# Three edits to a three-stage transformer kernel: early list places by one transfer, the last output step's order of products, and the first pair's rows in two parts

## The chip, the cores and the metric

One core of one Trainium2 chip runs the whole program. The metric is the device time of one execution in microseconds. Engines are called TensorE (PE in the profile; its weight loads are PEld), VectorE (DVE), ScalarE (ACT), GpSimd (POOL) and SyncE (SP, which here only issues transfers).

## What is computed

Three stages, each on 2304 tokens of 512 numbers (4 batches of 576 tokens, 8 heads of 64):

```python
scores = scale * np.matmul(q, k.transpose(0, 1, 3, 2))
mask = block_i >= block_j            # blocks of 64 positions
attn = softmax(np.where(mask, scores, -1e9))
x = matmul(attn, v)                  # -> [2304, 512]

h = x @ w_in                         # 512 -> 2048
x = (h - np.tanh(h)) @ w_out         # 2048 -> 512

do_compute = x @ w_skip > 0
e_idx = np.argmax(x[do_compute] @ w_gate, axis=1)        # 8 experts
y[mask] = gate_w[mask] * (np.maximum(xc[mask] @ w1[e], 0) @ w2[e])
out[do_compute] = xc + y
```

## The kernel before, in words

Every engine has a program of its own, written out by hand, and the engines meet in semaphores; no scheduler moves anything. The order on an engine is the order in its block of the source.

**Attention** (0 to 195 us). The 32 heads are taken in 16 pairs. For each pair, `load_rows` (L399) brings the rows of queries and keys, 96 rows by 6 tiles for each head, 144 KB in pieces of 256 bytes. Pair 0's queries are issued by SyncE in `load_pair` (L414), its keys by ScalarE (L722, L723); all four transfers raise the same semaphore, `qk_in[0]`. Then SyncE issues pair 0's values (four transfers) and pair 1's rows (four). TensorE turns the rows into columns in `turn_keys` and `turn_queries` (L1277, L1282; both by `turn_rows_of`, L1269): first 384 positions, then the other 192 (`TURNED`), both into the same PSUM bank, `a_ps` for keys and `d_ps` for queries, whose second part overlaps the first (`TURN_AT`). ScalarE copies keys out to `kt` (`keys_out`, L687) and VectorE queries to `qt` (`queries_out`, L886). `score` then makes the score products (L1320) in four steps a pair, numbered 0 to 3; VectorE takes each step's maxima (L902), ScalarE the exponentials (L703). `o_few` and `o_many` are PSUM areas of other banks, which hold attention's results and are first used when pair 0 is weighed with its values.

**The two-matrix stage** (195 to 597 us). The tokens are taken in five chunks, 0 to 3 of 512 tokens and 4 of 256 (`each_chunk`, L386; chunks 1 and 2 are a loop). In a chunk, f runs over 16 tiles of the hidden 2048. Every matrix is split in a high and a low part, and each product is done as three (high by high, low by high, high by low). For each f TensorE does `hidden` (L1375: 12 products), ScalarE the tanh (L800), VectorE g (L1106), its high part g_hi (L1108) and its low part g_lo (L1110); `output` (L1390) adds tile f's 12 products into four accumulators, two steps later. It waits for both parts of g:

```python
pe.wait_ge(g_hi_done, FT * c + f + 1)
pe.wait_ge(g_lo_done, FT * c + f + 1)
```

At the end of a chunk `output(14)` and `output(15)` follow each other with no `hidden` between them. Then ScalarE copies the accumulators out. ScalarE and VectorE also split the next chunk's x (`split_x`), VectorE right behind the chunk's last g_lo.

**The routed stage** (597 to 792 us). Tokens are sorted into one list for each expert, in DRAM (`lists`, 8-byte entries of token and gate). When chunks 0 to 3 are listed, VectorE orders the experts by size (`order_experts`) and computes where the biggest expert's first three tiles stand in its list (`order_tiles`, L1076, in chunk 4 at f = 8). GpSimd reads these three places (`rec_early`, L604, three transfers, each after loading its own base number), then gathers the tokens' rows (`xg_first`, `xg_second`, `xg_third`, L607). All three gathers raise one semaphore, `early_xg`, and `turn_early` (L1501) waits for all of them. TensorE turns the first tile between `output(14)` and `output(15)` of chunk 4. Three early tiles and eleven others follow, two matrices each, while SyncE brings expert weights.

Of the kernel before, what the change touches and what calls it, by code (L numbers as in the profile page):

```python
# [16 lines left out]
F32 = mybir.dt.float32  # L17
# [7 lines left out]
P = 128  # L25


def routed_transformer_block(
# [27 lines left out]
    RT = P  # L56
# [133 lines left out]
    o_w, o_early, o_base = sb("o_w", [1, NE], F32), sb("o_early", [1, NE], F32), sb("o_base", [1, EARLY], F32)  # L190
    o_real, o_j = sb("o_real", [1, EARLY], F32), sb("o_j", [1, NTAB], F32)
    o_pm, o_pp, order = sb("o_pm", [1, NE, NE], F32), sb("o_pp", [1, NE, NE], F32), sb("order", [1, NE], I32)
    early_base, rec_early = sb("early_base", [1, EARLY], I32), sb("rec_early", [P, EARLY, 2], I32)
# [86 lines left out]
    with ctx:  # L280
# [26 lines left out]
        bank_zero, swap_ready, passed = sem("bank_zero"), sem("swap_ready"), sem("passed")  # L307
        qk_in, v_in = [sem("qk_in0"), sem("qk_in1")], [sem("v_in0"), sem("v_in1")]
# [30 lines left out]
        early_in, early_xg, early_zero = sem("early_in"), sem("early_xg"), sem("early_zero")  # L339
# [72 lines left out]
        def _(sp):  # L412

            def load_pair(u):  # L414
# [3 lines left out]
                for h in range(2):  # L418
                    load_rows(sp, q, q_rows, u, h)
                    if u > 0:  # L420
                        load_rows(sp, k, k_rows, u, h)
# [7 lines left out]
            load_pair(0)  # L429
# [77 lines left out]
        def _(pool):  # L507
# [90 lines left out]
            pool.wait_ge(rows_stored, 16 * NR * (NCH - 1))  # L598
            pool.memset(xg_early[EARLY - 1][:], 0.0).then_inc(early_zero, 1)
            pool.wait_ge(early_zero, EARLY)  # L600
            pool.wait_ge(early_ready, 1)
            for i in range(EARLY):
                at = number(pool, early_base[0:1, i:i + 1], SLOTS)
                pool.dma_start(rec_early[:, i, :], lists[bass.ds(at, P)]).then_inc(early_in, 16)  # L604
            pool.wait_ge(early_in, 16 * EARLY)
            for i in range(EARLY):
# [4 lines left out]
                ).then_inc(early_xg, 16)  # L611
# [70 lines left out]
        def _(act):  # L682
# [4 lines left out]
            def keys_out(u, n):  # L687
                act.wait_ge(act_full, A_TURN["k", u, n])
                high(kt[:, u % 2, TURNED[n]:TURNED[n + 1]],
                     a_ps[:, TURN_AT[n]:TURN_AT[n] + TURNED[n + 1] - TURNED[n]]).then_inc(act_free, 1)  # L690
# [31 lines left out]
            act.dma_start(k_rows[:, 0, :, 0:BLK], heads(k, 0)[0].rearrange("(t p) d -> p t d", p=QT)).then_inc(qk_in[0], 16)  # L722
            act.dma_start(k_rows[:, 0, :, BLK:P], heads(k, 0)[1].rearrange("(t p) d -> p t d", p=QT)).then_inc(qk_in[0], 16)  # L723
# [920 lines left out]
```

## Time and profile before

| what | value |
|---|---|
| median of 3 runs | 793.68 us (793.31 to 795.92) |
| the profiled execution's own time | 793.63 us |
| its span on the core | 791.9 us |
| granted TensorE clock, mean | 0.998 |
| TensorE busy | 774.8 us (98%) |
| VectorE, ScalarE, GpSimd busy | 501.6, 296.3, 252.0 us |
| bytes moved | 69.27 MB |

The span runs from the first to the last instruction of the core; the execution's own time is 1.7 us more. All times in the rows count from the start of the span. The ends of matrix products are modelled, so their starts are the safer numbers, and the distance from one start to the next shows the pace.

### The profile page before, as it was taken

What the parts mean: (1) busy time and instruction counts of PE and PEld (TensorE: products, weight loads), DVE (VectorE), ACT (ScalarE), POOL (GpSimd) and SP (SyncE); (2) the same over time, 40 slices, a digit from 0 to 9 for tenths busy, and PEclk for the clock granted to TensorE, in tenths of its full rate; (3) what the DMA queues carried; (4) which work ended last, traced back from release to release, by engine and by line L of the source; (5) the groups of instructions that cost most, each with busy time, mean ns of one, the idle gap of its engine ahead of it and who ended that gap; (6) DMA issues with size and microseconds to landing.
All of it is one profiled execution on the core that took longest, in us unless ns stands there. A gap on an engine that the chain in (4) does not pass through costs nothing.

```text
span 791.9 us, 14922 instructions
## 1 busy us (share of the span) xinstructions
PE 774.8 (98%) x4600; PEld 605.9 (77%) x4601; DVE 501.6 (63%) x1242; ACT 296.3 (37%) x738; POOL 252.0 (32%) x307
## 2 busy tenths in 40 slices
PE   5999999999999999999999999999999999999996
PEld 3565556555888888888888888888998888888885
DVE  4887888876543376665766566654558565666653
ACT  3676767675101121113011220112217264555642
POOL 4767677776870000002000200002131223333333
PEclk9999999999999999999999999999999999999999
DMA  8243454321337330001000010000172376655564
GB/s 183 75 99 92 103 118 113 87 72 36 109 78 2 53 122 0 1 1 54 0 0 0 0 54 1 0 1 1 54 192 88 123 241 203 201 211 193 178 212 148
DMA packets 88154, 69.27 MB, mean 87 GB/s; under 512 B 66962, under 2 KB 66962, under 8 KB 88104
## 3 DMA queue, kind: packets, MB, share of 16 engines
q1 hardware_dynamic: 83160, 62.93, 29.7%
q0 software_dynamic: 3760, 5.38, 2.1%
q8 instruction: 30, 0.49, 0.3%
q10 hardware_dynamic: 1184, 0.30, 0.2%
q14 instruction: 20, 0.16, 0.1%
HBM read 62.97 MB, written 8.84 MB: 91 GB/s over the span
## 4 chain that ended last, share of the span: by engine, by line
PE 73%; DMA 14%; issue 5%; DVE 3%; POOL 2%; POOLq 1%; SPq 0%; DVEq 0%
PE psum L1372 50%; DMA xg<-out_dram,rec_next 8%; PE psum L1320 7%; PE psum L1342 6%; PE psum L1291 6%; DMA out_dram<-y_rows,rec_now 4%; PE psum L1273 2%; DMA out_dram<-y_rows,rec_early 2%; POOL rec_next L629 1%; PE psum L1468 1%; DMA q_rows<-in_q_dram 1%; DVE neg_max L902 1%; DVE we L1219 1%; POOLq L395 0%; POOL probs L558 0%
## 5 line engine op out<-in xcount | busy, mean ns | idle before, releaser
L800 ACT ACTIVATE g<-psum 128x512 f32<-128x512 f32 (+1 forms) x80 | 44.5, 556 | 306.8 <-PE psum L1372 306.8
L1106 DVE TENSOR_TENSOR g<-psum,g 128x512 f32<-128x512 f32 (+1 forms) x80 | 51.0, 638 | 157.6 <-ACT g L800 157.4
L583 POOL DMA_INDIRECT lists<-rec,slot_i x18 | 19.2, 1069 | 331.5 <-DVE slot_i L1040 327.5
L558 POOL TENSOR_SCALAR probs<-probs,row_inv 128x384 f32<-128x384 f32 (+2 forms) x96 | 99.0, 1042 | 57.1 <-DVE row_inv L909 57.1
L1372 PE MATMUL psum<-x_hi,wi_hi 128*128 128x512 f32 x256 | 100.1, 391 | 0.0
L1372 PE MATMUL psum<-x_hi,wi_lo 128*128 128x512 f32 x256 | 99.7, 389 | 0.0
L1372 PE MATMUL psum<-x_lo,wi_hi 128*128 128x512 f32 (+1 forms) x256 | 99.6, 389 | 0.0
L703 ACT ACTIVATE probs<-psum,neg_max 128x576 f32<-128x576 f32 (+2 forms) x144 | 74.6, 526 | 34.4 <-DVE neg_max L902 33.0
L1136 DVE TENSOR_TENSOR we<-w_half,we x96 | 59.0, 685 | 33.3 <-ACT we L684 33.3
L1372 PE MATMUL psum<-wo_hi,g_hi 128*128 128x512 f32 x192 | 74.9, 390 | 0.1
L1372 PE MATMUL psum<-wo_lo,g_hi 128*128 128x512 f32 x192 | 74.7, 389 | 0.0
L1372 PE MATMUL psum<-wo_hi,g_lo 128*128 128x512 f32 x192 | 74.7, 389 | 0.0
L684 ACT ACTIVATE we<-w_half (+1 forms) x112 | 60.1, 620 | 30.9 <-PE psum L1559 27.7
L902 DVE TENSOR_REDUCE neg_max<-psum 128x1 f32<-128x576 f32 (+2 forms) x144 | 62.9, 484 | 13.5 <-PE psum L1320 13.4
L1554 PE MATMUL psum<-we,xe_hi 128*128 (+1 forms) x240 | 61.0, 396 | 0.0
L1320 PE MATMUL psum<-kt,qt 64*64 64x64 f32 (+7 forms) x640 | 59.7, 435 | 0.8 <-DVE qt L888 0.5
L1579 PE MATMUL psum<-we,he_hi 128*128 (+1 forms) x240 | 58.8, 397 | 0.5 <-DVE y_rows L1202 0.5
L1342 PE MATMUL psum<-pt,v_rows 128*64 128x320 f32 (+4 forms) x448 | 56.1, 370 | 0.4 <-DVE pt L896 0.4
L1110 DVE TENSOR_TENSOR g_lo<-g,g_hi 128x512 fp32r<-128x512 f32 (+1 forms) x80 | 54.7, 683 | 2.8
L1372 PEld LDWEIGHTS psum<-x_hi,wi_lo 128*128 128x128 f32 x256 | 48.1, 188 | 10.1
L1372 PEld LDWEIGHTS psum<-x_hi,wi_hi 128*128 128x128 f32 x256 | 48.1, 188 | 10.0 <-issue 0.2
L1372 PEld LDWEIGHTS psum<-x_lo,wi_hi 128*128 128x128 f32 x256 | 48.1, 188 | 9.8
(229 smaller groups left out, 1486.7 us busy)
## 6 DMA issues: line engine op xcount, KB each, us to landing
w_half<-in_moe_w_dram SPq DMA_DIRECT2D x64, 512.0 KB, 3.8
q_rows<-in_q_dram SPq DMA_DIRECT2D x32, 144.0 KB, 3.0
out_dram<-x_rows SPq DMA_DIRECT2D x18, 256.0 KB, 2.1
k_rows<-in_k_dram SPq DMA_DIRECT2D x30, 144.0 KB, 3.2
v_rows<-in_v_dram SPq DMA_DIRECT2D x32, 128.0 KB, 2.3
w_raw<-in_moe_w_in_dram SPq DMA_DIRECT2D x16, 256.0 KB, 3.5
w_raw<-in_moe_w_out_dram SPq DMA_DIRECT2D x16, 256.0 KB, 2.6
wide_x<-w_rows SPq DMA_DIRECT2D x4, 256.0 KB, 5.3
```

What stands on the lines that cost most here:

```text
L558: pool.tensor_scalar(p, p, row_inv[:, j, m:m + 1], None, ALU.mult).then_inc(short_normed, 1)
L684: return act.activation(dst, src, ACT.Copy)
L703: act.activation(probs[:, PROB_AT[i]:PROB_AT[i] + BLK * (i + 1)], scores(i), ACT.Exp, bias=neg_max[:, i:i + 1], accum_out=row_sum[:, j, m: ...
L902: dve.tensor_reduce(neg_max[:, i:i + 1], scores(i), AX_X, ALU.max, negate=True).then_inc(maxed, 1)
L1106: dve.tensor_tensor(g_f, h_at(f, first, last), g_f, ALU.subtract).then_inc(g_done, 1)
L1110: dve.tensor_tensor(g_at(g_lo, f, last), g_f, g_at(g_hi, f, last), ALU.subtract).then_inc(g_lo_done, 1)
L1136: ins = dve.tensor_tensor(lo, w_half[:, bass.ds(h % 2, 1), cols].rearrange("p o n -> p (o n)"), hi, ALU.subtract)
L1320: mm = pe.matmul(scores(i)[BLK * g:BLK * g + BLK, lo:hi], qt[own, u % 2, BLK * i:BLK * i + BLK], kt[own, u % 2, lo:hi], start=True, stop=T ...
L1342: mm = pe.matmul(dst[own, :], v_rows[0:k, u % 2, c, own], pt[0:k, u % 2, at:at + step * (n - 1) + 1:step, own], start=first, stop=last, sk ...
L1372: mm = pe.matmul(dst, w, m, start=(first and n == 0), stop=(last and n == 2), skip_group_check=True)
L1554: pe.matmul(dst, xe_hi[:, kk, :], weights(h, part, F2 * kk + 512 * n), start=(kk == part == 0), stop=False, skip_group_check=True)
L1579: pe.matmul(y_ps, he_hi[:, t, :], weights(h, part, DM * t), start=(t == part == 0), stop=False, skip_group_check=True)
```

## The change

Three edits.

1. *First rows in two parts.* Pair 0's rows come as 384 positions of both heads and then 192, by `load_first`: four transfers in place of two on SyncE's queue, and four in place of two on ScalarE's. Each part has a semaphore of its own (`first_in`). For pair 0 the second part is turned into `o_few` and `o_many` in place of `a_ps` and `d_ps`, and its transposes wait for no copy.
2. *Last outputs with g's high half first.* In the step f = 15 of every chunk, the eight products that read g_hi come first for all four accumulators, and only then comes the wait for g_lo and the four products with it. In all other steps the order within a triple is now high-high, high-low of the weights, low-high, where g's low part was in the middle.
3. *Early list places by one transfer.* The three places are consecutive in the list, so one base number is computed (four VectorE steps fewer) and one transfer reads them. The memset of the third tile stands behind its issue. Each gather has its own semaphore.

The diff, cut to its core:

```diff
+        def load_first(eng, src, dst, n, h):
+            ts = slice(TURNED[n] // QT, TURNED[n + 1] // QT)
+            eng.dma_start(dst[:, 0, ts, BLK * h:BLK * h + BLK],
+                          heads(src, 0)[h, TURNED[n]:TURNED[n + 1]].rearrange("(t p) d -> p t d", p=QT)).then_inc(first_in[n], 16)
+        def turned_in(bank, first_bank, u, n):
+            own = first_bank if u == 0 and n == 1 else bank
+            at = 0 if u == 0 else TURN_AT[n]
+            return own[:, at:at + TURNED[n + 1] - TURNED[n]]
...
-            load_pair(0)
+            for n in range(2):
+                for h in range(2):
+                    load_first(sp, q, q_rows, n, h)
             load_values(sp, 0)
             load_pair(1)
...
-            act.dma_start(k_rows[:, 0, :, 0:BLK], heads(k, 0)[0].rearrange("(t p) d -> p t d", p=QT)).then_inc(qk_in[0], 16)
-            act.dma_start(k_rows[:, 0, :, BLK:P], heads(k, 0)[1].rearrange("(t p) d -> p t d", p=QT)).then_inc(qk_in[0], 16)
+            for n in range(2):
+                for h in range(2):
+                    load_first(act, k, k_rows, n, h)
...
             def turn_rows_of(rows, u, n, bank):
-                pe.wait_ge(qk_in[u % 2], 64 * (u // 2 + 1))
+                if u == 0:
+                    pe.wait_ge(first_in[n], 64)
+                else:
+                    pe.wait_ge(qk_in[u % 2], 64 * ((u + 1) // 2))
...
             def turn_keys(u, n):
-                if not (n == 1 and u >= 2):
+                if u == 1 or u >= 2 and n == 0:
                     act_bank(A_TURN["k", u, n])
-                turn_rows_of(k_rows, u, n, a_ps).then_inc(act_full, 1)
+                turn_rows_of(k_rows, u, n, turned_in(a_ps, o_few, u, n)).then_inc(act_full, 1)
...
                 pe.wait_ge(g_hi_done, FT * c + f + 1)
-                pe.wait_ge(g_lo_done, FT * c + f + 1)
+                if f < FT - 1:
+                    pe.wait_ge(g_lo_done, FT * c + f + 1)
...
+                def pairs(n):
+                    if last or to_rest:
+                        wh, wl = wo_hi[:, f, P * n:P * n + P], wo_lo[:, f, P * n:P * n + P]
+                        return (wh, gh), (wl, gh), (wh, gl)
+                    th, tl = gh[:, RT * n:RT * n + RT], gl[:, RT * n:RT * n + RT]
+                    return (th, wo_hi[:, f, :]), (th, wo_lo[:, f, :]), (tl, wo_hi[:, f, :])
+                if f < FT - 1:
+                    for n in range(KC):
+                        mm = three(acc_ps[:, n, 0:w], pairs(n), f == 0, False)
                 else:
-                    for t in range(NR):
-                        th, tl = gh[:, RT * t:RT * t + RT], gl[:, RT * t:RT * t + RT]
-                        wh, wl = wo_hi[:, f, :], wo_lo[:, f, :]
-                        mm = three(acc_ps[:, t, :], ((th, wh), (tl, wh), (th, wl)), f == 0, f == FT - 1)
+                    for n in range(KC):
+                        for a, b in pairs(n)[0:2]:
+                            pe.matmul(acc_ps[:, n, 0:w], a, b, start=False, stop=False, skip_group_check=True)
+                    pe.wait_ge(g_lo_done, FT * c + f + 1)
+                    for n in range(KC):
+                        a, b = pairs(n)[2]
+                        mm = pe.matmul(acc_ps[:, n, 0:w], a, b, start=False, stop=True, skip_group_check=True)
...
             pool.wait_ge(rows_stored, 16 * NR * (NCH - 1))
+            pool.wait_ge(early_ready, 1)
+            at = number(pool, early_base[0:1, 0:1], SLOTS - LIST)
+            pool.dma_start(rec_early[:], lists[bass.ds(at, EARLY * P)].rearrange("(t p) c -> p t c", p=P)).then_inc(early_in, 16)
             pool.memset(xg_early[EARLY - 1][:], 0.0).then_inc(early_zero, 1)
             pool.wait_ge(early_zero, EARLY)
-            pool.wait_ge(early_ready, 1)
-            for i in range(EARLY):
-                at = number(pool, early_base[0:1, i:i + 1], SLOTS)
-                pool.dma_start(rec_early[:, i, :], lists[bass.ds(at, P)]).then_inc(early_in, 16)
-            pool.wait_ge(early_in, 16 * EARLY)
+            pool.wait_ge(early_in, 16)
...
-                ).then_inc(early_xg, 16)
+                ).then_inc(early_xg[i], 16)
...
             def turn_early(i):
-                pe.wait_ge(early_xg, 16 * EARLY)
+                pe.wait_ge(early_xg[i], 16)
```

How the order on the engines changes, at three places. TensorE at the start of the program, before; names in brackets are the semaphores waited for:

```order
L1273 MATMUL psum<-ident,k_rows 128x96 [waits swap_ready,qk_in0,bank_zero,ident_ready]
L1273 MATMUL psum<-ident,k_rows 128x96 x3
L1273 MATMUL psum<-ident,q_rows 128x96 [waits qk_in0]
L1273 MATMUL psum<-ident,q_rows 128x96 x3
L1273 MATMUL psum<-ident,k_rows 128x96 [waits qk_in0,act_free]
L1273 MATMUL psum<-ident,k_rows 128x96
L1273 MATMUL psum<-ident,q_rows 128x96 [waits qk_in0,dve_free]
```

And in the change, where the same transposes follow each other but the third and fourth group wait for rows alone:

```order
L1283 MATMUL psum<-ident,k_rows 128x96 [waits swap_ready,first_in0,bank_zero,ident_ready]
L1283 MATMUL psum<-ident,k_rows 128x96 x3
L1283 MATMUL psum<-ident,q_rows 128x96 [waits first_in0]
L1283 MATMUL psum<-ident,q_rows 128x96 x3
L1283 MATMUL psum<-ident,k_rows 128x96 [waits first_in1]
L1283 MATMUL psum<-ident,k_rows 128x96
L1283 MATMUL psum<-ident,q_rows 128x96 [waits first_in1]
```

The waits for the copies (`act_free`, `dve_free`) are gone. Next, TensorE in the last output step of chunk 0, before:

```order
L1372 MATMUL psum<-wo_hi,g_hi 128x512 [waits raw_used,g_lo_done,g_hi_done]
L1372 MATMUL psum<-wo_hi,g_lo 128x512
L1372 MATMUL psum<-wo_lo,g_hi 128x512
L1372 MATMUL psum<-wo_hi,g_hi 128x512
L1372 MATMUL psum<-wo_hi,g_lo 128x512
L1372 MATMUL psum<-wo_lo,g_hi 128x512
```

(two more such triples follow), and in the change, the whole step:

```order
L1429 MATMUL psum<-wo_hi,g_hi 128x512 [waits raw_used,g_hi_done]
L1429 MATMUL psum<-wo_lo,g_hi 128x512
L1429 MATMUL psum<-wo_hi,g_hi 128x512
L1429 MATMUL psum<-wo_lo,g_hi 128x512
L1429 MATMUL psum<-wo_hi,g_hi 128x512
L1429 MATMUL psum<-wo_lo,g_hi 128x512
L1429 MATMUL psum<-wo_hi,g_hi 128x512
L1429 MATMUL psum<-wo_lo,g_hi 128x512
L1433 MATMUL psum<-wo_hi,g_lo 128x512 [waits g_lo_done]
L1433 MATMUL psum<-wo_hi,g_lo 128x512 x3
```

The wait for g_lo stands eight products later. Last, GpSimd when it fetches the early tiles, in the change (before, the memset of `xg_third` came first and then three transfers of `rec_early`, each behind a load of its own base):

```order
L614 DMA rec_early<-lists 128x3x2
L615 MEMSET xg_third 128x512
L619 DMA xg_first<-out_dram,rec_early 128x512 [waits early_in,early_zero]
L619 DMA xg_second<-out_dram,rec_early 128x512
L619 DMA xg_third<-out_dram,rec_early 128x512
```

Two of three transfers are gone, and the memset stands behind the one that is left.

## Rows read from the trace of the kernel before

**Rows 1.** The page: busy time of each engine, and the chain that ended last.
```profile
PE 774.8 (98%) x4600; PEld 605.9 (77%) x4601; DVE 501.6 (63%) x1242; ACT 296.3 (37%) x738; POOL 252.0 (32%) x307
...
PE 73%; DMA 14%; issue 5%; DVE 3%; POOL 2%; POOLq 1%; SPq 0%; DVEq 0%
```

**Rows 2.** The chain of waits, first 14 us: start us, us, what.
```profile
1.41 4.86 DMA q_rows<-in_q_dram
...
6.41 1.53 PE psum L1273 x8
...
7.96 0.57 DVE qt L888
...
9.19 0.37 DVE qt L888
...
9.70 3.27 PE psum L1320 x18
12.96 1.46 PE psum L1273 x8
```

**Rows 3.** Timeline of all engines, first 20 us: start us, us, engine line operation tiles.
```profile
0.95 0.95 SPq L401 DMA_DIRECT2D q_rows<-in_q_dram  x2
...
6.18 0.52 SPq L401 DMA_DIRECT2D k_rows<-in_k_dram  x1
...
14.65 1.08 PE L1320 MATMUL psum<-kt,qt 64*64 64x512 f32 x8 [0.24 <-ACT probs L703]
...
15.80 1.22 DVE L902 TENSOR_REDUCE neg_max<-psum 128x1 f32<-128x512 f32 x2
```

**Rows 4.** Transfers issued near 0.95, 1.41 and 6.18: size, us to landing.
```profile
q_rows<-in_q_dram SPq DMA_DIRECT2D x1, 144.0 KB, 3.6
...
k_rows<-in_k_dram ACTq DMA_DIRECT2D x1, 144.0 KB, 3.9
...
k_rows<-in_k_dram SPq DMA_DIRECT2D x1, 144.0 KB, 4.6
```

**Rows 5.** Timelines of PE and DVE, ends of chunks 0 and 3.
```profile
277.87 0.39 PE L1372 MATMUL psum<-wo_lo,g_hi 128*128 128x512 f32 x1
278.25 0.47 PE L1372 MATMUL psum<-wo_hi,g_hi 128*128 128x512 f32 x1
278.56 0.39 PE L1372 MATMUL psum<-wo_hi,g_lo 128*128 128x512 f32 x1
...
541.33 0.39 PE L1372 MATMUL psum<-g_hi,wo_lo 128*128 128x512 f32 x1
541.76 0.47 PE L1372 MATMUL psum<-g_hi,wo_hi 128*128 128x512 f32 x1
542.07 0.40 PE L1372 MATMUL psum<-g_lo,wo_hi 128*128 128x512 f32 x1
...
540.92 0.69 DVE L1110 TENSOR_TENSOR g_lo<-g,g_hi 128x512 fp32r<-128x512 f32 x1
```

**Rows 6.** Timelines of POOL and PE, early tiles, and the last gather's landing.
```profile
581.48 0.59 POOL L604 DMA_DIRECT2D rec_early<-lists  x1 [1.54 <-issue]
...
587.50 1.08 POOL L607 DMA_INDIRECT xg_first<-out_dram,rec_early  x1 [3.16 <-DMA rec_early<-lists]
...
590.23 1.00 POOL L607 DMA_INDIRECT xg_third<-out_dram,rec_early  x1 [0.31 <-issue]
...
xg_third<-out_dram,rec_early POOLq DMA_INDIRECT x1, 5.0
...
595.42 0.60 PE L1498 MATMUL psum<-ident,xg_first 128*128 128x128 f32 x4
```

**Rows 7.** The page, costliest groups: count, busy us, mean ns, idle before.
```profile
L1372 PE MATMUL psum<-x_hi,wi_lo 128*128 128x512 f32 x256 | 99.7, 389 | 0.0
...
L1372 PE MATMUL psum<-wo_lo,g_hi 128*128 128x512 f32 x192 | 74.7, 389 | 0.0
```

**Rows 8.** Tile k_rows, first 20 us: duration ns least/median/most, first and last start.
```profile
L1273 PEld LDWEIGHTS psum<-ident,k_rows x12: 138/224/231, 6.4 to 15.7; 96*128 96x128 f32 x12
```

More of the change, by code:

```diff
@@ L338, in routed_transformer_block @@
         counted_early, o_step, order_ready, base_ready = sem("counted_early"), sem("o_step"), sem("order_ready"), sem("base_ready")
-        early_in, early_xg, early_zero = sem("early_in"), sem("early_xg"), sem("early_zero")
+        early_in, early_xg, early_zero = sem("early_in"), [sem(f"early_xg{i}") for i in range(EARLY)], sem("early_zero")
         first_columns, early_ready = sem("first_columns"), sem("early_ready")
@@ L688, in keys_out @@
                 act.wait_ge(act_full, A_TURN["k", u, n])
-                high(kt[:, u % 2, TURNED[n]:TURNED[n + 1]],
-                     a_ps[:, TURN_AT[n]:TURN_AT[n] + TURNED[n + 1] - TURNED[n]]).then_inc(act_free, 1)
+                high(kt[:, u % 2, TURNED[n]:TURNED[n + 1]], turned_in(a_ps, o_few, u, n)).then_inc(act_free, 1)
             def first_out(u, j):
@@ L887, in queries_out @@
                 dve.wait_ge(dve_full, D_TURN["q", u, n])
-                dve.tensor_scalar(qt[:, u % 2, TURNED[n]:TURNED[n + 1]], d_ps[:, TURN_AT[n]:TURN_AT[n] + TURNED[n + 1] - TURNED[n]],
+                dve.tensor_scalar(qt[:, u % 2, TURNED[n]:TURNED[n + 1]], turned_in(d_ps, o_many, u, n),
                                   SCALE, None, ALU.mult).then_inc(dve_free, 1)
@@ L1081, in order_tiles @@
                 step(dve.tensor_scalar(o_w[:], o_w[:], float(LIST), None, ALU.mult))
-                step(dve.tensor_tensor(o_real[:], tile_k[:, 0, 0:EARLY], o_max[:].to_broadcast([1, EARLY]), ALU.is_lt))
                 step(dve.memset(o_early[:], 0.0))
@@ L1269, in turn_rows_of @@
             def turn_rows_of(rows, u, n, bank):
-                pe.wait_ge(qk_in[u % 2], 64 * (u // 2 + 1))
+                if u == 0:
+                    pe.wait_ge(first_in[n], 64)
+                else:
+                    pe.wait_ge(qk_in[u % 2], 64 * ((u + 1) // 2))
                 for m in range((TURNED[n + 1] - TURNED[n]) // QT):
-                    at = TURN_AT[n] + QT * m
-                    last = pe.transpose(bank[:, at:at + QT], rows[:, u % 2, TURNED[n] // QT + m, :], ident[0:QT, 0:QT])
+                    last = pe.transpose(bank[:, QT * m:QT * m + QT], rows[:, u % 2, TURNED[n] // QT + m, :], ident[0:QT, 0:QT])
                 return last
             def turn_keys(u, n):
-                if not (n == 1 and u >= 2):
+                if u == 1 or u >= 2 and n == 0:
                     act_bank(A_TURN["k", u, n])
-                turn_rows_of(k_rows, u, n, a_ps).then_inc(act_full, 1)
+                turn_rows_of(k_rows, u, n, turned_in(a_ps, o_few, u, n)).then_inc(act_full, 1)
             def turn_queries(u, n):
-                if not (n == 1 and u >= 2):
+                if u == 1 or u >= 2 and n == 0:
                     dve_bank(D_TURN["q", u, n])
-                turn_rows_of(q_rows, u, n, d_ps).then_inc(dve_full, 1)
+                turn_rows_of(q_rows, u, n, turned_in(d_ps, o_many, u, n)).then_inc(dve_full, 1)
             def turn_probs(j, cs, bank):
```

18 lines of the change are left out of this document (5 added, 13 removed).

## The prediction

> **What bounds the kernel now.** I read the page first. TensorE is busy for 774.8 of 791.9 us, and it stands for 73% of the chain that ended last [rows 1]; the transfers in that chain belong to the last stage, where TensorE never stops either. So a step gains only where it moves TensorE itself, and I looked for the places where TensorE stands still. The change touches two kinds.
>
> The first is the start. In the chain of waits, the queries' last transfer lands at 1.41 + 4.86 = 6.27 us; then TensorE and VectorE take turns. Eight transposes of 384 keys and queries run from 6.41 to 7.94, VectorE copies the queries (7.96, 0.57 us), the transposes of the other 192 wait for the copies because they go to the same PSUM banks, VectorE copies again (9.19, 0.37 us), and the first score product stands at 9.70 [rows 2]. The transposes wait for all four transfers of pair 0. The landings, from issue time and time to landing: the queries' first half at 0.95 + 3.6 = 4.55, the keys' last half at 1.41 + 3.9 = 5.3, the queries' last at 6.27 [rows 2 to 4].
>
> The second is the last output step of chunks 0 to 3. TensorE's products start every 0.227 us, but the first of this step starts 0.38 us after its predecessor in chunk 0 (277.87 to 278.25) and 0.43 in chunk 3 (541.33 to 541.76), and the next follows after 0.31 in both [rows 5]. VectorE's g_lo ends at 540.92 + 0.69 = 541.61; with nothing to wait for TensorE would have started at 541.56. So this is a wait for g_lo. The operation that makes g_lo reads g_hi, so g_hi was there at 540.92, 0.64 us before TensorE wanted it.
>
> **The change, part by part.**
> *Last outputs with g's high half first.* Eight of the twelve products now need g_hi alone, and g_lo is wanted 8 x 0.227 = 1.8 us later. The stall goes wholly: 0.38 + 0.31 - 2 x 0.227 = 0.24 us in chunk 0, and 0.43 + 0.31 - 0.45 = 0.29 in chunk 3. The two chunks between show the same pattern, so the sum of four is 0.95 to 1.15; I take 1.1, as three of them are in the middle of the run like chunk 3. In chunk 4 there is no stall to remove: the transposes of the first early tile stand ahead of the step, at 595.42 [rows 6], and its g_lo is long done. Nothing is added, the twelve products are the same. What is late next: ScalarE's copies of the sums hang on the end of this step and VectorE's split for the next chunk on g_lo, so both move with it or were ahead of it.
>
> *The other outputs, 75 of them.* Only the order of the three products in a triple changes. Products of the first matrix keep a weight twice running in their triple, those of the outputs of chunks 0 to 2 change it each time; both have a mean of 389 ns [rows 7]. I take 0.
>
> *First rows in two parts.* Each of the two queues now carries 2 x 96 KB and then 2 x 48 KB, in place of 2 x 144 KB. The first part is two thirds of a queue's bytes. On SyncE's queue half of them land at 4.55 and all at 6.3; a third of the way between is 5.1 us. The bounds are 4.55 (as if half were enough) and 6.3 (no earlier than all). The second part lands with the last byte, at 6.3 as before. From there: transposes from 5.25 (0.14 after landing, as now), done at 6.8, VectorE's copy until 7.4. The other transposes go to o_few and o_many and no longer wait for copies; they follow at 6.6, after the second landing, and end at about 7.45; VectorE's second copy until 7.85; first score product at 8.0 in place of 9.70. That is 1.7 us. With the first part at 6.3 the same steps end at 9.15 (0.55 us, the gain of the free banks alone); at 4.55 the second part at 6.3 bounds it, and it is 7.85 (1.85 us). I take 1.6, a little under the middle, because both queues must have brought both heads.
>
> SyncE issues two more transfers ahead of v and pair 1, about 0.5 us each (0.95 us for two now), so the issue of pair 1's last transfer moves from 6.18 to 7.2. It landed 4.6 us after it, at 10.8 [rows 3, 4]; TensorE wanted it at 12.96 in the chain, and now wants it at 11.3. A transfer that takes 4.6 us waits for the bytes ahead of it, which are the same bytes, so I leave it at 10.8 and charge nothing. If the whole 1.0 came through, it would land at 11.8 and cost 0.5. ScalarE's two more issues end at about 3, far ahead of its first copy at 6. After that, pair 0 is a chain of products, maxima, exponentials and copies that hand on to each other; nothing in it is tied to the clock on the wall but pair 1's rows. So the 1.6 goes through to the end.
>
> *Early list places by one transfer.* GpSimd issues one transfer (at 581.48 now stands the first of three), does a memset behind it, and gives each gather a semaphore of its own. VectorE loses four small steps, hidden behind products that run on without a gap. The gathers start at 587.50, the last is issued at 590.23 and lands 5.0 us later, at 595.2; TensorE's first early transpose stands at 595.42 [rows 6]. So TensorE doesn't wait now, by 0.2 us, and this part is worth 0: TensorE's own products cover it. It makes room: two issues fewer (0.6 us each at the least) and the first gather's semaphore instead of the last's (2.7 us), some 4 us in all. The one transfer has 384 pieces where each of three had 128; it would have to take 4 us longer than one of those before TensorE saw it. Without this part the 0.2 us would be the whole cover, but then too the gathers would come earlier along with TensorE.
>
> **Sum**, against the profiled execution's own 793.63 us (span 791.9), which is 0.05 below the median of the three runs, 793.68: -1.1 - 1.6 + 0 = -2.7, so **790.9 us**.
>
> **Rivals.**
> *The start gives less.* Two ways: the first part lands no earlier than the whole did (0.55 in place of 1.6), or pair 1's rows come late (1.1). For it: on SyncE's queue the second half took 1.7 us longer than the first, on ScalarE's it was done 1.0 us earlier, so a queue's share of the engines is not even. Against it: on SyncE's queue half was there at 4.55. Time: from 793.63 - 1.1 - 0.55 to 793.63 - 1.1 - 1.1, 791.4 to 792.0. Chance 0.18. The Trainium skill, in "DMA: Bandwidth & Descriptors", on queues, rings and completion order, says that completion is not first-in, first-out per issuing engine; here the two halves of the queries landed in their order, 1.7 us apart.
>
> *TensorE's clock rises when it did, not earlier.* TensorE's weight loads for the rows of pairs 0 and 1 take a median of 224 ns and at the least 138 [rows 8]. The slow ones stand before 14.1 us, the fast ones after 15.6; these are the two levels, 1.2 and 2.4 GHz, though the granted clock reads 1.00 in that stretch. Ahead of the rise TensorE was busy from 9.70 on without a pause. If the rise follows the work, it comes 1.6 us earlier and the sum stands. If it stays at 14.1 or later, the products of step 2 (14.65, 1.08 us at the high level), then at 13.1, take up to 0.8 us longer; VectorE's maxima at 15.80 start right behind them [rows 3], so it counts in full: -2.7 + 0.8 gives 791.7. Chance 0.12. The Trainium skill has this in "TensorE: Matmul & The Clock Gate", part 1: the low level is the default, activity releases it, and the moment differs from run to run. No run here shows that yet; by it an earlier rise is as possible as a late one.
>
> *The last outputs' wait moves instead of going.* The next chunk's first product comes earlier, and an operand there is late by as much. Then only 1.6 is left: 792.0. Against it: those operands hand on from the same end, and between the end of a chunk and its successor no gap shows now. Chance 0.05.
>
> *Slower than before: the new order of the triples costs.* 75 x 12 = 900 products now follow in another order. The gain is used up at 2.7 us / 900 = 3 ns each. Just after the stalls single products start 0.23 us apart in place of 0.227, so such amounts exist; at 8 ns each it would be +7.2 - 2.7, 798.1. Against it are the equal means of [rows 7]. Chance 0.05.
>
> **How the numbers follow.** The forecast has 0.60: 790.9, with its own range 790.0 to 791.5. The low end is 1.85 + 1.15 + 0.6 for an early clock (the transposes of pair 1, 1.46 us [rows 2], at the high level), 3.6 below. The high end of the range takes in the first three rivals and stops at 792.3, so that the slower one and the tails stay out. A measurement of this kernel can tell about 0.3% from no change, 2.4 us: the line is 791.3. The forecast lies beyond it by 0.4 only, so a tenth of its chance falls within, and an early clock gives a little back from the first rival: faster 0.56, same 0.39, slower 0.05.
>
> **What would show it.** First transpose at 5.2 to 5.3 and first score product at 8.0 to 8.3; the transposes of pair 1 with no wait before them. At the ends of chunks 0 to 3 products 0.227 us apart, the outputs' last four waiting for nothing. The gathers of the early tiles 2 us earlier or more, and TensorE's transpose of the first one as gapless as now. All triples at 389 ns. I am wrong if pair 1's transposes wait for rows, if the gap of 0.43 us turns up at another product, or if the middle of a chunk has become longer.

## The result and the profile after

| | before | changed |
|---|---|---|
| device time, median of 10 executions each, us | 793.70 (793.30 to 795.92) | 791.46 (790.12 to 792.22, and one disturbed execution of 805.65) |
| profiled execution: own time, span, us | 793.63, 791.9 | 790.21, 788.5 |
| TensorE busy, us | 774.8 | 772.7 |

The ratio of the times, without the disturbed execution, is 0.9959 with a 95% interval of 0.9948 to 0.9970: the change is faster, by 2.4 to 4.1 us (the two medians alone are 2.2 apart). The forecast was 790.9 us; the profiled execution lies 0.7 below it, the median 0.6 above. Both are inside the range, but the parts of the sum are not all the size that was forecast, and one mark came out wrong.

The page of the changed kernel: TensorE's row and the chain's shares, which answer to [rows 1].

```profile
PE 772.7 (98%) x4600; PEld 605.7 (77%) x4601; DVE 500.2 (63%) x1238; ACT 296.3 (38%) x738; POOL 248.7 (32%) x305
...
PE 73%; DMA 14%; issue 5%; DVE 3%; POOL 2%; POOLq 1%; ACT 0%; SPq 0%; DVEq 0%
```

The shares are the same. TensorE is busy 2.1 us less, though its products are the same 4600. Products overlap (each lasts 0.39 us and the next starts 0.227 us behind it), so that the waits at the chunk ends counted almost wholly as busy; a part of the start runs at the higher clock.

The chain of waits of the changed kernel, first 14 us (start us, us, what), answers to [rows 2].

```profile
1.42 3.37 DMA q_rows<-in_q_dram
...
4.92 2.17 PE psum L1283 x12
...
7.11 0.37 DVE qt L900
...
7.61 2.22 PE psum L1330 x12
...
9.86 1.23 DVE neg_max L914 x2
...
11.12 1.41 ACT probs L714 x4
12.57 1.13 PE psum L1330 x4
```

The first parts of all four transfers are there at 4.79 (forecast 5.1), all 12 transposes now run in one row, and the first score product is at 7.61 instead of 9.70. The timeline of TensorE, same kernel:

```profile
7.61 3.27 PE L1330 MATMUL psum<-kt,qt 64*64 64x384 f32 x20 [0.54 <-DVE qt L900]
11.25 0.52 PE L1283 MATMUL psum<-ident,k_rows 96*128 96x96 f32 x4 [0.37 <-DMA k_rows<-in_k_dram]
...
12.57 1.08 PE L1330 MATMUL psum<-kt,qt 64*64 64x512 f32 x8 [0.47 <-ACT probs L714]
```

Two things stand here. Pair 1's transposes wait 0.37 us for rows: the forecast had said no wait. And four of them take 0.52 us where the first four of pair 0 took 0.87: TensorE's clock is at its high level (2.4 GHz) before 11.25. In before it was still at the low one (1.2 GHz) at 13.59, where four transposes of the queries take 0.82 us instead of 0.49, and rose before 14.65 [rows 3, 8]. The timeline of TensorE, before:

```profile
12.89 0.90 PE L1273 MATMUL psum<-ident,k_rows 96*128 96x96 f32 x4
...
13.59 0.82 PE L1273 MATMUL psum<-ident,q_rows 96*128 96x96 f32 x4
```

The ends of chunks 0 and 3, timelines of TensorE and VectorE, answer to [rows 5].

```profile
275.56 0.39 PE L1382 MATMUL psum<-wo_hi,g_lo 128*128 128x512 f32 x1
275.78 0.39 PE L1429 MATMUL psum<-wo_hi,g_hi 128*128 128x512 f32 x1
276.01 0.39 PE L1429 MATMUL psum<-wo_lo,g_hi 128*128 128x512 f32 x1
...
538.17 0.39 PE L1382 MATMUL psum<-g_lo,wo_hi 128*128 128x512 f32 x1
538.40 0.39 PE L1429 MATMUL psum<-g_hi,wo_hi 128*128 128x512 f32 x1
...
537.76 0.69 DVE L1118 TENSOR_TENSOR g_lo<-g,g_hi 128x512 fp32r<-128x512 f32 x1
```

The gaps of 0.38 and 0.43 us are gone; every product starts 0.22 to 0.23 us after the one before. g_lo ends at 538.45 and is wanted eight products after 538.40, at 540.2.

The early tiles, timelines of GpSimd and TensorE, and the landings of the transfers (us from issue), answer to [rows 6].

```profile
576.98 0.81 POOL L614 DMA_DIRECT2D rec_early<-lists  x1 [5.53 <-issue]
...
582.16 1.09 POOL L619 DMA_INDIRECT xg_first<-out_dram,rec_early  x1 [3.82 <-DMA rec_early<-lists]
...
584.86 1.13 POOL L619 DMA_INDIRECT xg_third<-out_dram,rec_early  x1 [0.30 <-issue]
...
xg_first<-out_dram,rec_early POOLq DMA_INDIRECT x1, 3.8
...
xg_third<-out_dram,rec_early POOLq DMA_INDIRECT x1, 6.7
...
591.93 0.60 PE L1520 MATMUL psum<-ident,xg_first 128*128 128x128 f32 x4
```

TensorE's first early transpose came 3.49 us earlier than before, the gathers 5.3 to 5.4, so they have 1.9 us more. But the last one lands at 584.86 + 6.7 = 591.6, where before it took 5.0: 1.7 of the 1.9 us are eaten by a slower landing. What gives room is the semaphore of each gather: the first tile's rows are there at 582.16 + 3.8 = 586.0, 5.9 us ahead, and the third tile is not wanted before 609.55. In before the first gather took 3.6 us and was there at 591.1, 4.3 us ahead, so that 4.1 of the 5.7 us of new room are the semaphore's and 1.6 the earlier issue's.

The page's costliest groups, same kernel, answer to [rows 7].

```profile
L1382 PE MATMUL psum<-x_hi,wi_lo 128*128 128x512 f32 x256 | 99.7, 389 | 0.0
...
L1382 PE MATMUL psum<-wo_lo,g_hi 128*128 128x512 f32 x180 | 70.0, 389 | 0.0
```

**Where the time went.** TensorE's starts, before minus changed: first row transpose 1.49; first score product 2.08; pair 2's first transpose 2.31 (23.72 to 21.41), and that stays until chunk 0's outputs; chunk 4's first product 3.48 (544.60 to 541.12); first early transpose and the routed stage's last one 3.49; the own times differ by 3.42. So against this one profile of before the start gave 2.31, the four chunk ends 1.17, the early lists nothing. Two more profiles with the old start (only_outputs and lists_alone, below) have pair 2's first transpose at 23.19 and 23.34 instead of 23.72; against them the start gave 1.8 and 1.9.

### The profile page after: what moved, and what is told of

Same layout as the page of the kernel before. It is cut to its first block, busy times and chain, and to the rows that moved or that the text cites. A ratio compares the mean times of both kernels' runs of the same rounds, so it can differ in the third digit from the quotient of the medians.

```text
span 788.5 us, 14905 instructions
## 1 busy us (share of the span) xinstructions
PE 772.7 (98%) x4600; PEld 605.7 (77%) x4601; DVE 500.2 (63%) x1238; ACT 296.3 (38%) x738; POOL 248.7 (32%) x305
## 4 chain that ended last, share of the span: by engine, by line
PE 73%; DMA 14%; issue 5%; DVE 3%; POOL 2%; POOLq 1%; ACT 0%; SPq 0%; DVEq 0%
PE psum L1382 49%; DMA xg<-out_dram,rec_next 7%; PE psum L1330 7%; PE psum L1352 6%; PE psum L1301 6%; DMA out_dram<-y_rows,rec_now 4%; PE psum L1283 2%; DMA out_dram<-y_rows,rec_early 2%; PE psum L1429 1%; DVE neg_max L914 1%; POOL rec_next L641 1%; PE psum L1490 1%; DVE we L1227 1%; PE psum L1433 1%; POOLq L395 0%
## 5 line engine op out<-in xcount | busy, mean ns | idle before, releaser
L1382 PE MATMUL psum<-wo_hi,g_lo 128*128 128x512 f32 x180 | 70.0, 389 | 0.0
L1382 PE MATMUL psum<-wo_hi,g_hi 128*128 128x512 f32 x180 | 70.0, 389 | 0.0
L1382 PE MATMUL psum<-wo_lo,g_hi 128*128 128x512 f32 x180 | 70.0, 389 | 0.0
```

The costliest lines, as they stand in the source:

```text
L1382: mm = pe.matmul(dst, w, m, start=(first and n == 0), stop=(last and n == 2), skip_group_check=True)
```

## The experiments

Times below are medians, with those of the kernel before on the same chip; for single executions the profiled one's own time. Marks are starts on TensorE in the profiled execution of each kernel, in us. "Level" is TensorE's clock while the first four transposes of pair 1 and the first eight score products behind them ran, read from how long they took (high: 0.52 to 0.55 us and 1.08; low: 0.85 to 0.90 and 1.97; 0.78 is between, the level rose within the four).

| kernel | first transpose | first score | pair 1 | pair 2 | level at pair 1's transposes, scores |
|---|---|---|---|---|---|
| before | 6.41 | 9.70 | 12.89 | 23.72 | low, high |
| only_outputs | 6.16 | 9.45 | 12.65 | 23.19 | low, high |
| lists_alone | 6.32 | 9.61 | 12.80 | 23.34 | rising (0.78), high |
| changed | 4.92 | 7.61 | 11.25 | 21.41 | high, high |
| changed_again | 5.04 | 7.73 | 11.29 | 21.48 | high, high |
| old_triples | 4.93 | 7.63 | 10.99 | 21.36 | high, high |
| only_rows | 4.90 | 7.60 | 11.24 | 22.53 | low, low |
| no_one_list | 4.80 | 7.50 | 11.63 | 22.93 | low, low |
| pair1_first | 4.89 | 7.59 | 10.78 | 21.32 | high, high |
| split_alone | 4.91 | 8.20 | 11.45 | 22.26 | low, high |
| banks_alone | 6.33 | 9.03 | 12.22 | 23.54 | low, low |
| warm_start | 4.90 | 7.34 | 11.08 | 21.23 | high, high |
| warm_pair1 | 4.89 | 7.61 | 10.81 | 21.65 | low, high |
| warm_pair1_again | 4.74 | 7.15 | 8.99 | 19.94 | high, high |

**The outputs alone.** Lists and first rows as before; of the diff only what concerns the output products is in, from the later wait on:

```diff
-                pe.wait_ge(g_lo_done, FT * c + f + 1)
+                if f < FT - 1:
+                    pe.wait_ge(g_lo_done, FT * c + f + 1)
...
```

> The last outputs' order alone (and the new order within the triples), rows and lists as in the kernel before. Theory (each of the three edits gives what its own stall was): the trace is the same as before up to 277 us, TensorE gains 0.24 to 0.29 us at each of four chunk ends, 1.17 in all, and the span is 1.2 us shorter; no wait at the first early tile, as the gathers come earlier by the same 1.17. Rival (the gathers hang on transfers of expert weights and not on TensorE's pace, so the 0.2 us of cover is used up): 1.17 gained up to 541 us and up to 0.9 of it given back at the transposes of the first early tile.

Measured: 793.89 (before 794.18), ratio 0.9996 (0.9985 to 1.0006), so not told apart from before. The marks say where it went: from pair 2's transposes to chunk 4's first product it takes 519.71 us where before took 520.88, the whole 1.17; but then TensorE waits. Its timeline, and the row of its waits by line (us, times, longest):

```profile
593.60 0.28 PE L1372 MATMUL psum<-g_lo,wo_hi 128*128 128x256 f32 x1
594.00 0.66 PE L1510 MATMUL psum<-ident,xg_first 128*128 128x128 f32 x4
...
PEld psum L1510 <- DMA xg_third<-out_dram,rec_early: 0.3, 1, 0.3
```

The last gather was issued 2.0 us earlier than before (588.21), as the forecast's "the gathers would come earlier along" has it, but took 5.7 us to land instead of 5.0. The cover of 0.2 us was too thin for that. From chunk 4's first product to its last output it is 52.91 us, before and in the changed kernel 52.57.

**The first rows alone.** Outputs and lists as before; load_first, turned_in and the waits on first_in are in:

```diff
+                if u == 0:
+                    pe.wait_ge(first_in[n], 64)
+                else:
+                    pe.wait_ge(qk_in[u % 2], 64 * ((u + 1) // 2))
...
```

> Pair 0's rows in two parts alone, outputs and lists as before. Theory: first score product 2.1 us earlier, pair 2's transposes 2.3 us earlier, and 2.3 us from there to the end; time 791.3. Rival (the 2.3 us need luck with the moment of TensorE's clock rise): the first score product 2.1 us earlier, but pair 2's transposes only 1.3 to 2.0 earlier if the transposes of pair 1 still run at the low level.

Measured: 792.75 (before 794.18), ratio 0.9978 (0.9968 to 0.9988). The first score product is 2.10 us earlier as in the whole change, pair 2's transposes only 1.19. The timeline of TensorE:

```profile
11.24 0.87 PE L1289 MATMUL psum<-ident,k_rows 96*128 96x96 f32 x4 [0.38 <-DMA k_rows<-in_k_dram]
...
12.69 1.97 PE L1336 MATMUL psum<-kt,qt 64*64 64x512 f32 x8
```

Same start to 0.02 us, same wait of 0.38, but the low level up to the score products of step 2. That is the second rival's mechanism, and its price here is 22.53 - 21.41 = 1.1 us (the rival said up to 0.8), 0.9 of them in the eight score products. Here too TensorE waits 0.2 us for the last gather.

**The change without the one list transfer.** The lists go back, with one semaphore for all gathers:

```diff
-            pool.dma_start(rec_early[:], lists[bass.ds(at, EARLY * P)].rearrange(...)).then_inc(early_in, 16)
+            for i in range(EARLY):
+                at = number(pool, early_base[0:1, i:i + 1], SLOTS)
+                pool.dma_start(rec_early[:, i, :], lists[bass.ds(at, P)]).then_inc(early_in, 16)
```

> The changed kernel with the early lists' places fetched by three transfers again and one semaphore for all gathers. Theory (the list edit is hidden behind TensorE): the same span as the changed kernel, 788.5, to 0.2 us; the last gather lands some 0.2 us before TensorE's first early transpose, as in the kernel before. Rival (the cover of 0.2 us breaks in this arrangement): TensorE waits there by up to 1 us, and the span is that much longer.

Measured: 791.34 (before 794.18), ratio 0.9955 (0.9938 to 0.9972): by the median no different from the whole change. In the profile TensorE waits 0.2 us again, 52.74 us for the stretch of 52.57. The clock rose late again, and pair 1's transposes waited 0.88 us for rows.

**The old order of the triples**, in the steps before the last:

```diff
-                        mm = three(acc_ps[:, n, 0:w], pairs(n), f == 0, False)
+                        a, b, low = pairs(n)
+                        mm = three(acc_ps[:, n, 0:w], (a, low, b), f == 0, False)
```

> The changed kernel with g's low half in the middle of the triple again in the first fifteen output steps; the last step stays as changed. Theory (the order of a triple costs nothing): all products at 0.227 us start to start, span equal to the changed kernel's to 0.1 us. Rival (the order costs or gives some ns per product): 900 products at 1 ns would be 0.9 us either way, seen as a change between the start of chunk 0 and the end of chunk 3 and not elsewhere.

Measured: 790.43 in a single execution; from pair 2's transposes to chunk 4's first product 519.69 us, with the new order 519.71. The order of the triples costs nothing: 900 products, under 0.03 us in all. The span is 788.8 against 788.5, not equal to 0.1 as expected; the difference lies behind the last transposes of the routed stage, where this edit changes nothing.

**The first rows' two edits apart.** *banks_alone*: whole heads by one transfer each as before, but step 3's turns go to their own banks (first hunk). *split_alone*: two parts, but the old banks and their waits (second hunk):

```diff
-            for n in range(2):
+            for n in range(1):
                 for h in range(2):
                     load_first(sp, q, q_rows, n, h)
...
-            own = first_bank if u == 0 and n == 1 else bank
-            at = 0 if u == 0 else TURN_AT[n]
+            own, at = bank, TURN_AT[n]
```

> The changed kernel, but pair 0's rows come as whole heads again (two transfers a queue, one semaphore), while the second transposes still go to the free banks and wait for no copy. Theory (start gain = 1.5 us from the earlier first part + 0.6 from the free banks): first transpose near 6.4 as in the kernel before, first score product 3.3 instead of 2.7 ... that is 2.7 us after it, at 9.1. Rival (the free banks give nothing, since VectorE's copies set the pace anyway): 3.3 us after it, at 9.7.

> The changed kernel, but the second transposes of pair 0 go to the same banks as the first and wait for the copies again; rows still in two parts. Theory: first transpose at 4.9, first score product 3.3 us after it, at 8.2. Rival (the second part is what sets the end): first transpose at 4.9 and first score product no later than in the changed kernel, 7.6.

Measured: 792.50 and 792.33, a single execution each (before 793.82). The timeline of TensorE, banks_alone:

```profile
6.33 0.88 PE L1282 MATMUL psum<-ident,k_rows 96*128 96x96 f32 x4 [6.33 <-DMA q_rows<-in_q_dram]
...
9.03 3.26 PE L1329 MATMUL psum<-kt,qt 64*64 64x384 f32 x20 [0.54 <-DVE qt L899]
...
13.98 1.97 PE L1329 MATMUL psum<-kt,qt 64*64 64x512 f32 x8 [0.21 <-ACT probs L713]
```

and split_alone:

```profile
4.91 0.87 PE L1282 MATMUL psum<-ident,k_rows 96*128 96x96 f32 x4 [4.91 <-DMA q_rows<-in_q_dram]
...
8.20 3.26 PE L1329 MATMUL psum<-kt,qt 64*64 64x384 f32 x20 [0.54 <-DVE qt L899]
```

From the first transpose to the first score product it takes 2.70 us with the free banks and 3.29 without, as in before (9.70 - 6.41): 0.59 for the banks, 1.4 to 1.5 for the two parts, and the two add up to the 2.08 of the whole. That holds at this mark. At pair 2's transposes banks_alone is only 0.18 us ahead of before (23.54 against 23.72): its score products of step 2 ran at the low level.

**Pair 1's rows ahead of pair 0's values**: in the changed kernel SyncE issues them in the other order.

```diff
-            load_values(sp, 0)
             load_pair(1)
+            load_values(sp, 0)
```

> The changed kernel with pair 1's rows issued ahead of pair 0's values. Theory (pair 1's rows are 0.4 us late in the changed kernel, and this is hidden only when TensorE's clock has risen by then): its transposes start right behind the scores, near 10.8, without a wait; pair 2's transposes at 21.2 to 21.4 if the clock has risen by 12 us, at 22.0 to 22.4 otherwise. Rival (the late rows cost nothing): the same times as in the changed kernel with the same clock.

Measured: 790.38 in a single execution. The timeline of TensorE:

```profile
10.78 0.55 PE L1283 MATMUL psum<-ident,k_rows 96*128 96x96 f32 x4
...
12.53 0.98 PE L1330 MATMUL psum<-kt,qt 64*64 64x512 f32 x6 [0.87 <-ACT probs L714]
```

The wait for rows is gone, the transposes come 0.47 us earlier, and the next score products only 0.04: they wait for ScalarE's exponentials either way, 0.87 us instead of 0.47. So pair 1's late rows cost nothing in such an execution.

**Early work for the clock**: ten transposes of the identity ahead of the first rows, output unused.

```diff
+            for _ in range(10):
+                pe.transpose(s_ps[:, 0:P], ident[:], ident[:])
             turn_keys(0, 0)
```

> The changed kernel with ten transposes of the identity on TensorE ahead of pair 0's rows; their results are overwritten and not used. Theory (the start's time differs from run to run by the moment at which TensorE's clock rises, and earlier work makes it rise earlier): first transpose of rows unchanged at 4.9, the rise before 9 us, the first pair's products up to 1.5 us shorter, pair 2's transposes at 20 to 21 in place of 21.4 to 22.9, and a median 1 to 2 us below the changed kernel's with less scatter. Rival (the rise hangs on something else than TensorE's work, or the VectorE chain sets the pace): the same median and scatter as the changed kernel.

Measured: 791.20 (789.95 to 799.35; before 793.82), ratio 0.9975 (0.9955 to 0.9995), no better than the change. The timeline of TensorE:

```profile
7.34 1.79 PE L1330 MATMUL psum<-kt,qt 64*64 64x384 f32 x20 [0.68 <-DVE qt L900]
11.08 0.52 PE L1283 MATMUL psum<-ident,k_rows 96*128 96x96 f32 x4 [1.94 <-DMA k_rows<-in_k_dram]
```

The clock was high from about 6, the 20 score products took 1.79 us instead of 3.27, and nearly all of that turned into a wait for pair 1's rows: pair 2's transposes gained 0.18. The profiled execution was 794.23 all the same: between the first and the last transposes of gathered rows in the routed stage it lost 3.1 us against the changed kernel, nearly all of it at three tiles that came 0.9 to 1.1 us late; the transposes around them waited 2.9 us for gathered rows. The timed executions scatter up to 799; why was not settled.

**Both together**, run twice.

> The change with both edits: ten transposes of the identity on TensorE ahead of the first rows, and pair 1's rows issued ahead of pair 0's values. With the early clock alone, pair 1's transposes waited 1.94 us for rows and stood at 11.08. Theory (the clock's rise and pair 1's rows are two limits in a row, each hidden by the other): pair 1's rows, issued about 2.3 us earlier, land near 8.8 to 9.3; pair 1's transposes start at 9.2 to 9.6 without a wait, and pair 2's at 19.9 to 20.6 instead of 21.23 to 21.41; the profile is 0.8 to 1.5 us under the change's for the start. Rival (VectorE's softmax of the first pairs bounds the start): pair 1's transposes move to 9.5, but pair 2's stay at 20.9 to 21.3, and the median is within 0.3 us of the version with the early clock alone (791.2).

> The kernel of warm_pair1 once more. There the ten early transposes brought no early clock: the first score products took 3.27 us, and the rise came only between 12.4 and 12.6, so that the combination it was made for was not seen. Theory (the moment of the rise differs between executions of one kernel): it lies elsewhere this time, by over 0.5 us; if before 7.5, score products 1.8 us, pair 1's transposes at 9.2 to 9.8 without a wait and pair 2's at 19.9 to 21.3. Rival (the rise hangs on what the kernel does, pair 1's rows ahead of the values included): scores again 3.2 to 3.3 us, pair 1's transposes at 10.8, pair 2's at 21.6 to 21.7. Median in either case 790.0 to 791.3.

Measured: 790.47 (before 793.96) and 791.77 (before 795.69, on a chip where before itself scattered from 793.2 to 799.1); ratios 0.9958 (0.9943 to 0.9973) and 0.9944 (0.9918 to 0.9971). In the first profile the ten transposes brought nothing: the scores took 3.27 us, the level was low until 12. In the second, the timeline of TensorE:

```profile
7.15 1.79 PE L1330 MATMUL psum<-kt,qt 64*64 64x384 f32 x20 [0.54 <-DVE qt L900]
8.99 0.52 PE L1283 MATMUL psum<-ident,k_rows 96*128 96x96 f32 x4
...
11.15 1.08 PE L1330 MATMUL psum<-kt,qt 64*64 64x512 f32 x8 [1.31 <-ACT probs L714]
```

It is the same program, so what the kernel does can't be all that sets the moment. The two ran on different chips, so this pair alone doesn't separate the execution from the chip; old_triples, only_rows and no_one_list ran on one chip with the same start up to pair 1's transposes, the first with the early rise and the other two with the late one. Where it rises early, pair 1's rows in time are worth 1.3 us more than warm_start had (19.94 against 21.23, one profile each), and the next bound is ScalarE, 1.31 us. This profiled execution was long, 799.44 us, for another reason: it lost 4.9 us between the first outputs and chunk 4, 2.8 of them in one wait for VectorE's g, and 4.2 in the routed stage. As the median gained nothing that can be told from the change (0.9958 for both), no version here is shown to beat it.

**The changed kernel again, and the lists alone.**

> The changed kernel itself, once more. Theory (the moment at which TensorE's clock rises differs between executions): first transpose again at 4.8 to 5.0 and first score product at 7.5 to 7.8, but pair 2's transposes anywhere from 21.3 (rise before 11.3) to 22.9 (rise after 15), and the time of the profiled execution accordingly 790.1 to 791.7; median 790.5 to 791.9. Rival (the rise is fixed by what the kernel does): pair 2's transposes again within 0.1 us of 21.41 and the profiled execution within 0.3 us of 790.2.

> Of the change only the early list places by one transfer with a semaphore for each gather; outputs and first rows as before. Theory (the lists save nothing where TensorE did not wait, as in the profile of before): all marks of TensorE to 595.4 are as before, the gathers are issued about 2 us earlier, TensorE's first early transpose follows without a wait, and the median is within 0.5 us of before. Rival (in most executions of before TensorE waits there 0.1 to 0.4 us for the gathers): the median is 0.2 to 0.5 us under before, with the same marks up to 593 us, and the profile of before was an execution in which the wait did not show.

Measured: changed_again 790.42 (790.20 to 791.13; before 793.96), ratio 0.9958 (0.9945 to 0.9970), marks as the first time to 0.12 us. The clock rose before 11.3 again, so this run by itself stands on the rival's side; it is only_rows and the two runs of warm_pair1 that show the spread. lists_alone 793.98 (before 793.96), ratio 1.0007 (0.9989 to 1.0024): alone the lists are worth nothing, as TensorE did not wait there in before. The last gather was issued at 588.18 instead of 590.23 and took 6.8 us.

## Why the prediction held, and where it missed

- *Last outputs, -1.1.* Right: 1.17, and from the stretch alone: 519.69 to 519.75 us in the profiles of kernels with the edit against 520.88 to 520.95 in those without, but for warm_pair1_again, which lost 4.9 us there. g_hi was there, g_lo came in time, and nothing moved to another product.
- *First rows, -1.6.* The mechanism was right, the term too small: 2.31. Three pieces. The first part was estimated to land at 5.1 and landed at 4.79, with the first transpose at 4.92 instead of 5.25: 0.33. The way from there to the first score product was worked out as 2.75 us and was 2.69. And I then took 1.6 for a worked-out 1.7, to be careful. That gives 2.08 at the first score product. Another 0.23 came behind it, and the change did not earn it. It was not gained at pair 1's transposes, though the clock was high there: from the first score product to those of step 2 it is 4.95 us in before and 4.96 in the changed kernel, as ScalarE's exponentials set the end. It lies further on, at 1.29 against 1.05 us between the score products of step 3 (17.93 and 15.85) and the next transposes, where TensorE waits for VectorE. The timelines of VectorE and GpSimd, before:

```profile
16.93 0.60 POOL L546 CAST wi_hi<-w_raw 128x512 fp32r<-128x512 f32 x1
...
17.21 0.35 DVE L907 TENSOR_SCALAR row_sum<-row_sum 128x2 f32<-128x2 f32 x1
```

and the changed kernel:

```profile
14.62 0.60 POOL L559 CAST wi_hi<-w_raw 128x512 fp32r<-128x512 f32 x1
...
15.13 0.16 DVE L919 TENSOR_SCALAR row_sum<-row_sum 128x2 f32<-128x2 f32 x1
```

In before this small operation of VectorE takes 0.35 us instead of 0.16 and ends with GpSimd's, at 17.56 and 17.53. It stood later beside it as the queries of pair 1 had been turned at the low level (13.59, 0.82 us); that this is the reason is read from the order of the rows, no run sets it apart. In only_outputs and lists_alone, with the old start and the clock risen in time for the queries, the way from the first score product to pair 2 is 13.74 and 13.73 us, no longer than the changed kernel's 13.80 (before 14.02). So 0.23 of the 2.31 is luck with the one profile of before, and the start's own part is 1.8 to 2.1. The forecast's 0.6 for an early clock, at the low end of its range, did not come: with the old and the new start the exponentials come last.
- *"Pair 1's transposes with no wait before them."* Missed, and by the prediction's own words ("I am wrong if pair 1's transposes wait for rows") a sign that the mechanism was not right in this place. Issuing the last of these rows 0.83 us later (6.18 to 7.01) moved their landing from 10.8 to 11.1; I had left it at 10.8. TensorE waited 0.37 to 0.51 us in the two profiles of the change and 0.88 in no_one_list. The charge of 0 was right for another reason than the one given: ScalarE's exponentials end later still (pair1_first). That cover is there only where the clock has risen by then: in only_rows and no_one_list the score products of step 2 start right behind the transposes, and 0.5 us more of wait (0.88 against 0.38) put them 0.5 us further from the first score product (5.58 against 5.09). Where the clock is high before 7.3 the wait does cost: from the first score product to pair 2's transposes it is 13.89 us in warm_start and 12.79 in warm_pair1_again.
- *Early lists, 0.* Right for the edit alone, and the room came out at 5.9 us instead of 4. But most of it came from the semaphores (4.1 of 5.7 us); of the last gather's earlier issue, relative to TensorE, 1.7 of 1.9 us went to a slower landing. And the sentence that without this part the gathers would come earlier along was wrong in its result: in all three kernels that moved TensorE forward without the lists, TensorE waited, 0.17 to 0.34 us. So beside the other two edits the lists are worth about 0.2 us in a profile; in the medians that can't be seen.
- *Triples, 0*, and the rival that they cost: settled by old_triples. The rival of the moved wait fell with the even spacing.
- *The rival on the start* (the first part lands no earlier): not what happened. The four first parts landed at 4.79, 1.5 us before the whole did.
- *The rival on the clock* had 0.12 and a price of 0.8. The moment of the rise is not fixed by the change; it moves between executions. Of the five profiles with an equal start, up to pair 1's transposes (changed, changed_again, old_triples, only_rows, no_one_list), three had the rise before 11.3 and two after the score products that start at 12.7 and 13.1, and those cost 1.1 us and, with 0.5 us of longer wait for rows, 1.5. Five of the nine undisturbed executions of the first measurement lie at 791.3 to 792.2 and four at 790.1 to 790.6. That is what such a spread would make, but each measurement has only one profiled execution, so this is argued and not shown. Both profiles of the changed kernel itself have the early rise, and all five executions of changed_again lie at 790.2 to 791.1. The Trainium skill says in "TensorE: Matmul & The Clock Gate", part 1, that one kernel shows differing numbers of slow products in different runs; the traces agree, with the two profiles of warm_pair1 as the clearest case: 20 score products in 3.27 and in 1.79 us.
- *The sum.* By medians the edits one by one give 1.4 us (only_rows), 0.3 (only_outputs) and 0.0 (lists_alone), 1.7 together, where the three at once gave 2.2 and 3.5 in two measurements and the two without the lists 2.8. A wait of 0.2 to 0.3 us for the last gather appears in only_rows and only_outputs, and only_rows had the late clock in its profile; the rest lies within the intervals, 0.8 to 1.4 us either way for each, and is not resolved. The two terms of the forecast are shown by the marks in the traces, and only their sum by the times.

## What to carry to other kernels

Where two thirds of the operands are enough to start, give them transfers and a semaphore of their own, and look at what was queued behind them: here the next pair's rows came 0.3 us later, hidden only by another engine, ScalarE, that ended later still. A wait that the trace shows as nearly zero (0.2 us of cover) is to be counted as one that will appear when the engine in front of it comes earlier; the gathers' landing times of 5.0 to 6.8 us moved by more than that. And a difference of 1 us at the start of a kernel can't be read from one profile each: look first at which products ran at which level of TensorE's clock, and compare stretches between marks instead of ends. One profile of before is a sample too: here two more of the same start moved the gain by 0.4 to 0.5 us.

## What the runs showed of the hardware

- The granted clock reads 1.00 in the stretches from 4 to 17 us, also where TensorE's products ran at the low level; only the durations tell (0.87 or 0.52 us for four transposes, 1.97 or 1.08 for eight score products).
- With the rows' first transpose at 4.7 to 5.0, the high level came between about 6 and about 16 in different executions (in only_rows four transposes at 15.59 still took 1.12 us, in the changed kernel 0.66).
- A transfer issued earlier into a busy stretch need not be there earlier by as much: the last early gather was issued 7.1 us ahead of the transpose in the changed kernel and 5.2 in before, and took 6.7 and 5.0 us. In lists_alone it was issued 2.05 us earlier than in before and landed 0.25 us earlier.
- The second of pair 0's VectorE operations on row_sum (128x2) took 0.15 to 0.16 us in seven of the fourteen profiles and 0.35 to 1.12 in the other seven; in each of these it ended 0.02 to 0.03 us after a GpSimd operation that was running beside it (in only_rows at 17.26, GpSimd's wi_lo at 17.24).
